# Attention on new places in a fused attention and MoE kernel: the scores of a tile beside the values of the tile before

**Profiler page.** The page is one execution under the profiler, slowest core; times in us unless marked ns, Lnnn a source line. Parts: engine busy times, 40 slices in busy tenths (PEclk is TensorE's granted clock), DMA queues, the critical chain, the costliest instruction groups (busy, mean ns, idle before and its releaser), DMA issues. The chain is left out here.

```text
span 797.2 us, 18138 instructions
## 1 busy us (share of the span) xinstructions
PE 782.4 (98%) x7178; PEld 692.4 (87%) x7178; DVE 609.9 (77%) x1378; ACT 561.3 (70%) x980; POOL 76.5 (10%) x96
## 2 busy tenths in 40 slices
PE   7999999999999999999999999999999989999997
PEld 4888888888898888888888888889888889999996
DVE  5677887977897788879788977888956877866663
ACT  3778668868877788688688777874456567666651
POOL 1100000020001000100100020001031422222100
PEclk9999999999999999999999999999999999999999
DMA  8932455416324441733163235305008599878400
GB/s 295 382 119 67 146 147 130 87 35 171 94 67 59 147 115 42 141 125 84 17 183 105 67 46 155 80 15 184 2 14 297 194 359 310 230 233 288 153 16 28
DMA packets 91581, 108.20 MB, mean 136 GB/s; under 512 B 58079, under 2 KB 58079, under 8 KB 91360
## 3 DMA queue, kind: packets, MB, share of 16 engines
q1 hardware_dynamic: 88000, 100.65, 43.4%
q0 software_dynamic: 3488, 6.30, 2.4%
HBM read 80.52 MB, written 17.00 MB: 122 GB/s over the span
## 5 line engine op out<-in xcount | busy, mean ns | idle before, releaser
L1007 PE MATMUL h_ps<-xT_hi,in_hi 128*128 128x384 f32 x512 | 175.2, 342 | 0.1
L1007 PE MATMUL h_ps<-xT_hi,in_lo 128*128 128x384 f32 x512 | 172.8, 337 | 0.0
L1007 PE MATMUL h_ps<-xT_lo,in_hi 128*128 128x384 f32 x512 | 171.9, 336 | 0.0
L1021 PE MATMUL y_ps<-out_hi,g_hi 128*128 128x512 f32 x384 | 153.2, 399 | 0.3 <-DVE g_lo L1647 0.3
L1021 PE MATMUL y_ps<-out_lo,g_hi 128*128 128x512 f32 x384 | 151.4, 394 | 0.0
L1021 PE MATMUL y_ps<-out_hi,g_lo 128*128 128x512 f32 x384 | 151.3, 394 | 0.0
L1555 DVE CUSTOM_DVE_ANT_0 products<-x,w_rep 128x512 bf16<-128x512 f32 x189 | 129.8, 687 | 2.9
L1326 ACT ACTIVATE us<-us 128x384 f32<-128x384 f32 x128 | 67.3, 526 | 78.2 <-DVE us L1643 77.7
L1007 PEld LDWEIGHTS h_ps<-xT_hi,in_hi 128*128 128x128 f32 x512 | 96.2, 188 | 5.9 <-DVE xT_lo L1535 0.3
L1007 PEld LDWEIGHTS h_ps<-xT_lo,in_hi 128*128 128x128 f32 x512 | 96.2, 188 | 4.1
L1302 ACT ACTIVATE us<-h_ps 128x384 f32<-128x384 f32 x128 | 61.8, 483 | 49.4 <-PE h_ps L1007 48.0
(11 more groups left out here) (217 smaller groups left out, 1344.3 us busy)
## 6 DMA issues: line engine op xcount, KB each, us to landing
raw_b<-w SPq DMA_DIRECT2D x32, 512.0 KB, 6.5
raw_a<-w SPq DMA_DIRECT2D x32, 512.0 KB, 7.0
k_sb<-qk SPq DMA_DIRECT2D x22, 512.0 KB
v_sb<-v SPq DMA_DIRECT2D x22, 512.0 KB, 3.7
x_mid<-x SPq DMA_DIRECT2D x24, 256.0 KB, 6.9
out<-x SPq DMA_DIRECT2D x24, 256.0 KB, 7.0
q_sb<-qk SPq DMA_DIRECT2D x22, 256.0 KB
in_raw<-w_in SPq DMA_DIRECT2D x4, 1024.0 KB, 7.0
```

The lines of the kernel that those rows point to most:

```text
L1007: last = pe.matmul(h_ps[:, f % 2, 0:BN], w[:, dc, f * P:(f + 1) * P], x[:, half, dc, :], start=(n == 0), stop=(n == 3 * DC - 1))
L1021: last = pe.matmul(y_ps[:, j, :], g[:, f % RING, j * P:(j + 1) * P], w[:, f, :], start=(f == 0 and n == 0), stop=(f == FT - 1 and n == 2))
```

**Timings so far.**

| what | before |
|---|---|
| time, median of 3 | 797.25 us (796.93 to 799.56) |
| time of the profiled execution | 798.86 us |
| its span | 797.2 us |
| TensorE busy (PE) | 782.4 us, 98% |
| VectorE busy (DVE) | 609.9 us, 77% |
| ScalarE busy (ACT) | 561.3 us, 70% |
| granted TensorE clock, mean | 0.995 of full speed |

**Reference program.**

```python
# attention, for each chunk of 32 queries
scores = scale * np.matmul(q_c, k_full.transpose(0, 1, 3, 2))
scores = scores - np.max(scores, axis=-1, keepdims=True)
a = np.exp(scores)
a = a / (np.sum(a, axis=-1, keepdims=True) + 1e-09)
out[:, :, c_start:c_end] = np.matmul(a, v_full)
# dense layer: x is 3072 x 512, w_in 512 x 2048, w_out 2048 x 512
h = x @ w_in
g = h * np.cos(h)
x = g @ w_out
# then a router with one skip score and 8 gates, and for the rows of expert e
h = np.maximum(xc[mask] @ w1[e], 0.0)
y[mask] = gate_w[mask, None] * (h @ w2[e])
```

**Patch.** For the tiles of the attention from block 1 on, `scores` of tile 1 and `values` of tile 0 both stand at place 10, `scores` of tile 2 and `values` of tile 1 at place 18; `scores` of tile 0 is at 1 and `values` of tile 2 at 25. In each shared place the scores come first. The values of these blocks go to columns 256 to 511 of the banks, beside the scores. They no longer wait for the scores of the tile behind to be taken, and VectorE starts on the scores of tiles 1 and 2 only when the values beside them are written too. The other pieces and the dot products get new places. `join` and `x_join` write both 16 bit halves in one ScalarE instruction where there were two.

```diff
-ATTENTION = attention_at((2, 5, 7, 6, 9, 11, 12, 13, 17, 18), (8, 10, 13, 12, 16, 18, 18, 20, 23, 24),
-                         (13, 15, 19, 17, 22, 24, 24, 25, 27, 28))
-
-
-DOTS = (4, 5, 5, 6, 7, 7, 8, 10, 10, 11, 13, 15, 16, 17, 19, 19, 20, 21, 21, 22, 22, 23, 25, 25, 26, 26, 27)
+ATTENTION = attention_at((1, 4, 6, 5, 9, 10, 11, 13, 16, 17), (10, 11, 12, 12, 15, 18, 19, 21, 24, 25),
+                         (18, 19, 20, 20, 23, 25, 25, 26, 28, 29))
+
+
+DOTS = (4, 5, 6, 6, 7, 8, 8, 9, 11, 12, 13, 14, 14, 15, 16, 17, 19, 19, 21, 21, 22, 22, 23, 24, 24, 26, 27)
@@
         def values_bank(B, j):
+            if by_dma(B):
+                return s_ps[:, :, HP * WIN:HP * WIN + HP * HD]
             return y_ps[:, 1:3, 0:HP * HD] if is_first(B) and j != 1 else s_ps[:, :, 0:HP * HD]
@@ TensorE, values
-                        pe.wait_ge(s_free, T + 2 if by_dma(B) and j < BT - 1 else T + 1)
+                        pe.wait_ge(s_free, T + 1)
@@ ScalarE, join
-                    for t in range(2):
-                        act.activation(both[:, :, t], halvesT[:, t, :], ACT.Copy).then_inc(joined, 1)
+                    act.activation(both, halvesT[:, :, :].rearrange("p t n -> p n t"), ACT.Copy).then_inc(joined, 2)
@@ ScalarE, x_join
-                    for t in range(2):
-                        act.activation(both[:, :, :, t], x_halvesT[:, t, :].rearrange("p (c n) -> p c n", n=P),
-                                       ACT.Copy).then_inc(x_joined, 1)
+                    act.activation(both, x_halvesT[:, :, :].rearrange("p t (c n) -> p c n t", n=P), ACT.Copy).then_inc(x_joined, 2)
@@ VectorE, scores
                     dve.wait_ge(s_full, T + 1)
+                    if by_dma(B) and j > 0:
+                        dve.wait_ge(v_full, T)
```

**Outcome.** The edit hardly moved the run time (+0.27%).

| what | before | after |
|---|---|---|
| median | 796.72 us (22 executions) | 798.42 us (22 executions) |
| ratio, 95% interval | | 1.0027 (1.0019 to 1.0035) |
| profiled execution | 798.86 us | 800.83 us |
| its span | 797.2 us | 799.1 us |

I forecast 793.8 us, faster; the kernel became slightly slower. The same two kernels, measured again later, had the ratio 1.0003 (0.9993 to 1.0013), with 12 executions of the changed one: no difference. So the question is where 3.6 us of forecast gain went, and what was added in the first measurement.

A forecast was written before the change was run, and what follows sets the result against it. TensorE was taken to bound the blocks; 3.0 us from 12 saved round trips and 0.7 us of waits for taken values were summed to about 3.6 us less, giving 793.8 us, between 791.5 and 797.8.

The forecast's parts named there:

- TensorE bounds the blocks: Between 100 and 340 us TensorE idles 0.35 us in all, VectorE and ScalarE have room, so TensorE time counts.
- 3.0 and 0.7 us: The two savings summed: 12 x 0.25 = 3.0 us from paired insertions, 0.7 us from scores' waits for taken values.
- What a shared place saves: Two pairs in each of six blocks: 12 round trips between large and small matmuls go, 0.25 us each.
- the waits for taken values: Scores' waits in two places of the kernel before, 0.7 us, were to go.
- moved dot products lie off TensorE's path: Shorter joins and moved dot products were to pay nothing by themselves.
- the two shared places: Places 10 and 18: VectorE waits through scores and values; g's low part lands only some 0.3 us before `down` wants it.
- halves copied a place earlier make the join fit: Place 10: values would start near 267.1, join ended at 267.8 us; halves some 2 us earlier should make it fit.
- My strongest case against a gain: Chain late by about 0.6 us in both shared places of six blocks: 7 us of stalls, 801 us; slower given 0.11.

**Why the forecast of a gain was wrong.**

**What bounds.** I said that TensorE bounds the blocks and that only its time counts. That held: every difference below appears in the distance between its matmuls. The 9 us that ScalarE was relieved of bought no visible time; the single joins were not tried alone. Two small slips of the sum don't bear on this: 3.0 and 0.7 us make 3.7 and not 3.6, and 797.25 less 3.6 is 793.65 and not 793.8.

**What a shared place saves.** I took 0.25 us for each pair. The traces show 0.21 us: the second pair's step takes 5.93 us where two single insertions of 0.973 us and a plain step of 4.187 would make 6.13. Two pairs in six blocks save 2.5 us, and the waits for taken values (two in the trace before, 0.35 and 0.43 us of step time) went as well. This part was nearly right: 3.3 us by the steps against 3.6.

**The step that failed: what the moved pieces cost.** The main cause of the missing gain is that the new places of the first tile's pieces and of the dot products made TensorE wait, first for the low part of g and, with that cured, for the join. I said that moved dot products lie off TensorE's path and costed them and the first tile's earlier exponential, sum and halves as nothing, and looked for lateness only at the two shared places. It came one step ahead of the first one. With the exponential at place 4, its halves at 6 and two dot products at place 6, the low part of g of step 2 ended 0.4 us after TensorE was ready for it, and step 4 took 4.73 to 4.79 us where it should take 4.19, in every block. That is 6 x 0.57 = 3.4 us, as much as I had forecast as gain. Moving one dot product (0.69 us) one place on took this wait away in all six blocks, so it was VectorE's order that made it.

**The second step that failed: the join.** I argued that halves copied a place earlier make the join fit. The transpose did land early, 21.5 us into the block in five of the six, but the join began only at 24.1, because in ScalarE's order it stands behind the cosine of its step, and that cosine waits for VectorE. I had looked at the DMA and not at the order of the engine. As TensorE was already 0.57 us late, the join was just in time.

With the dot product alone moved, TensorE arrived earlier and waited 0.37 to 0.47 us for the join, so that the kernel took 796.79 us against a kernel before of 796.44: the first cure was given back one step later. With the dot product and the join both moved, a block took about 72.75 us instead of 73.33 and the kernel 795.23 us, 0.18% below the kernel before (0.08 to 0.27%), while the change unmodified took 796.80 us in the same measurement. So the saving of the pairs shows in the steps and in part in the time; the places given to the first tile's pieces had spent it.

By the steps the gain should have been about 3.4 us (0.44 a block and 0.8 for the waits for taken values) and 1.25 were measured: in the traced execution one block with a late transpose gave 1.7 us of it back, and whether that holds for the others is open. With dot product and stores moved and the pairs split again, the kernel took 796.98 us against 796.23 with the pairs, 0.75 us and not the 2.5 of two savings: the second pair saved 0.2 us a block or more, the first with its wait for the join lost about as much.

**Whether the pairs themselves make the chain late.** My strongest case against a gain was 7 us of stalls from VectorE's longer wait at places 10 and 18. It did not come: the two steps after each pair take 4.18 or 4.19 us in all six blocks of the changed kernel.

**The rest of the first measurement.** 798.42 us against 796.72 is 1.7 us more, and in the six blocks only one with a late transpose is out of line. In the traced execution, of 800.83 us, the first tile's transpose of block 4 landed after 8.4 us instead of 2.7. It had been issued behind six stores, which took 12 to 13 us to land themselves. TensorE's timeline and then its windows (us, busy, granted clock and DMA in the last columns):

```profile
343.67 1.10 PE L945 MATMUL s_ps<-v_sb,probsT 64*32 64x64 f32 x64 [2.90 <-ACT probsT L1264]
344.70 0.79 PE L1023 MATMUL y_ps<-out_hi,g_hi 128*128 128x512 f32 x1
345.29 0.63 PE L1023 MATMUL y_ps<-out_lo,g_hi 128*128 128x512 f32 x1
```

```profile
340.00:345.00 5.00, 2.10 (x129) 1.79 (x130) 0.46 (x2) 2.34 (x4) 0.00 (x0) 0.90 0.69 193
345.00:350.00 5.00, 5.00 (x20) 4.31 (x20) 4.93 (x12) 2.44 (x3) 0.00 (x0) 0.76 0.33 108
```

After standing for 2.9 us TensorE was granted less than the full 2.4 GHz: 0.90 and 0.76 as means of the two windows, and from 344.70 to 347.41 the y matmuls started 0.41 to 0.59 us apart instead of 0.23, about half the speed, which is the lower level of 1.2 GHz. The wait and these starts make the 4.46 us that the block is longer.

With the stores behind the transpose, in three kernels, that transpose landed after 2.7 us each time; with the stores ahead and the new places, in four traces, after 5.3 to 8.4 us. The Trainium skill's page "DMA: Bandwidth & Descriptors", section Queues, rings and completion order, says that each DMA engine takes the descriptors of one queue in ring order; the traces agree, with the transpose 0.9 to 1.0 us behind the last store in all four.

Nine of the 22 executions of the first measurement lay at 799.5 us or above, one of before's. Their mean granted clocks were 0.994 to 0.997, those of the other 13 were 0.996 to 0.999, which fits a stall followed by a stretch at the lower clock, though the ranges touch. That they had the same late landing is likely and not shown: only one of them has a trace, and when the changed kernel was measured again none of 12 executions lay above 799.06 us, with the stores still ahead. How much of the 1.7 us belongs to the kernel and how much to the conditions of the first measurement stays open.

**What to carry to other kernels.**

Saving time on the engine that bounds makes it arrive earlier at everything that it waits for, so each producer's slack has to be listed for the new arrival, also in the steps between the edited ones; a first cured wait may just uncover the next (0.57 us cured, 0.46 us given back). A data's landing time is not its consumer's start: read the order of the engine that takes it up, since a piece that is ready can stand behind one that waits for another engine. When a DMA that the path waits for is issued behind bulk stores, try the stores behind it: here that brought the latest landing from 5.3 to 8.4 us down to 2.7, though no gain in the median time was shown for it.

**What the hardware showed that I had not expected.**

An idle row understates a wait on TensorE: 0.29 us of idle time before a matmul went with a step 0.57 us longer, since the overlap with the matmul before and part of that with the next are lost too. The transposes of 128 x 512 values in two halves land in 2.7 us in most cases, but the tail is long, up to 8.4 us, and in the four traces with the new places and the stores ahead it was each time the first transpose of block 4 that landed 5.3 us or more after its issue. In blocks 3 to 6 of the first trace of the changed kernel the small indirect writes of the lists were also still landing 13 to 22 us into the block, latest in block 4; in block 2 they had landed by 10.7, and block 1 has none. Whether these writes slow the stores was not tried. And one ScalarE instruction that interleaves 2 x 512 16-bit values takes 1.16 us, where two that each write every other one take 1.42.
